# Gate and value products of a gated feed-forward layer by one level of Strassen's scheme

**Profile.** One profiled execution on the slowest core, in us unless ns is written; L12 is line 12 of the kernel. 1 busy time (PEld: TensorE's weight loads), 2 busy tenths in 40 slices (PEclk: granted clock), 3 DMA queues, 4 the chain that ended last, 5 costly groups with the idle time before them and its releaser, 6 DMA issues.

```text
span 1537.4 us, 23921 instructions
## 1 busy us (share of the span) xinstructions
PE 1499.7 (98%) x7626; PEld 1264.3 (82%) x7627; DVE 471.5 (31%) x751; ACT 425.4 (28%) x715; POOL 205.0 (13%) x291
## 2 busy tenths in 40 slices
PE   8999889999899999999999999999999999999998
PEld 8788868888778888878888888888888888888887
DVE  4777712224354242324412112122121121211211
ACT  5554412224344243323321121211212112112121
POOL 3323350110000110321101001010010110100000
PEclk9999799999999999999999999999999999999999
DMA  5663651114263241123310010000100001001000
GB/s 111 164 178 83 213 158 42 49 43 139 71 231 113 85 156 46 52 85 112 92 35 14 7 38 18 28 15 14 35 14 35 14 14 35 14 8 37 5 28 15
DMA packets 97194, 101.74 MB, mean 66 GB/s; under 512 B 41048, under 2 KB 65112, under 8 KB 97120
## 3 DMA queue, kind: packets, MB, share of 16 engines
q1 hardware_dynamic: 85872, 71.60, 15.5%
q0 software_dynamic: 5920, 19.40, 4.4%
q10 hardware_dynamic: 5328, 9.70, 1.7%
HBM read 71.32 MB, written 29.36 MB: 65 GB/s over the span
## 4 chain that ended last, share of the span: by engine, by line
PE 91%; POOL 2%; DVE 2%; issue 2%; ACT 2%; DMA 1%; ACTq 0%; DVEq 0%; POOLq 0%; SPq 0%
PE banks L921 85%; PE banks L1139 2%; PE banks L1128 1%; PE banks L1201 1%; POOL w_lo L591 1%; POOL prob L575 1%; PE banks L983 1%; PE banks L968 0%; ACT prob L782 0%; PE banks L1042 0%; PE banks L1021 0%; ACT xrow L742 0%; DMA orow<-ys,cur_idx 0%; DVE junk L1295 0%; ACT w_hi L830 0%
## 5 line engine op out<-in xcount | busy, mean ns | idle before, releaser
L921 PE MATMUL banks<-xt_hi,gv_hi 128*128 128x512 f32 (+1 forms) x864 | 329.3, 381 | 0.1
L921 PE MATMUL banks<-xt_hi,gv_lo 128*128 128x512 f32 (+1 forms) x864 | 326.4, 378 | 0.0
L921 PE MATMUL banks<-xt_lo,gv_hi 128*128 128x512 f32 (+1 forms) x864 | 326.2, 378 | 0.0
L1555 DVE TENSOR_TENSOR hm<-hm,banks 128x512 f32<-128x512 f32 (+1 forms) x108 | 71.1, 659 | 554.6 <-PE banks L921 554.1
L921 PEld LDWEIGHTS banks<-xt_hi,gv_lo 128*128 128x128 f32 x864 | 162.5, 188 | 30.5
L921 PEld LDWEIGHTS banks<-xt_hi,gv_hi 128*128 128x128 f32 x864 | 162.6, 188 | 30.0 <-issue 0.5
L921 PEld LDWEIGHTS banks<-xt_lo,gv_hi 128*128 128x128 f32 x864 | 162.7, 188 | 29.5
L900 ACT ACTIVATE hm<-banks 128x512 f32<-128x512 f32 (+1 forms) x108 | 62.0, 574 | 361.4 <-PE banks L921 355.1
L921 PE MATMUL banks<-o_hi,ht_hi 128*128 128x512 f32 x408 | 159.1, 390 | 0.9 <-DVE ht_lo L1557 0.8
L921 PE MATMUL banks<-o_lo,ht_hi 128*128 128x512 f32 x408 | 158.9, 389 | 0.0
L921 PE MATMUL banks<-o_hi,ht_lo 128*128 128x512 f32 x408 | 158.8, 389 | 0.0
(11 more groups left out here) (201 smaller groups left out, 1838.4 us busy)
## 6 DMA issues: line engine op xcount, KB each, us to landing
raw_a<-in_moe_w SPq DMA_DIRECT2D x48, 256.0 KB, 4.5
raw_b<-in_moe_w SPq DMA_DIRECT2D x48, 256.0 KB, 5.5
ys<-yrow ACTq DMA_DIRECT2D x37, 256.0 KB
x_in<-in_x SPq DMA_DIRECT2D x32, 256.0 KB, 4.5
w_raw<-in_moe_w SPq DMA_DIRECT2D x32, 256.0 KB, 4.2
x<-xrow SPq DMA_DIRECT2D x32, 256.0 KB, 4.2
out<-orow SPq DMA_DIRECT2D x32, 256.0 KB, 2.3
raw_gv<-in_moe_w_gate SPq DMA_DIRECT2D x10, 256.0 KB
```

The costliest lines, as they stand in the source:

```text
L921: return pe.matmul(o, lhs, rhs, start=start, stop=stop)
L1555: dve.tensor_tensor(hm[:, 0:n * P], hm[:, 0:n * P], bank[1][:, 0:n * P], ALU.mult).then_inc(hmul, 1)
```

**Old kernel.**

- median time of three runs: 1539.25 us
- span of the profiled execution: 1537.4 us
- PE (TensorE) busy: 1499.7 us, 98% of the span
- PEld (weight loads, overlapping): 1264.3 us, 82%
- DVE (VectorE): 471.5 us, 31%
- ACT (ScalarE): 425.4 us, 28%
- POOL (GpSimd): 205.0 us, 13%
- moved by DMA: 101.74 MB, mean 66 GB/s
- share of PE in the chain that ended last: 91%, 85% at the matmul helper's line

**Reference program.**

```python
def _moe2_ref(x, w_gate, w_val, w_out):
    g = x @ w_gate
    silu = g * (1.0 / (1.0 + np.exp(-g)))
    val = x @ w_val
    return (silu * val @ w_out).astype(np.float32)

def reference(**kwargs):
    ...
    attn_out = _attn_ref(**attn_kwargs)                  # [8, 8, 512 + 32, 64]
    x = attn_out.transpose(0, 2, 1, 3).reshape(B * S, H * D)
    x = _moe_ref(x=x, **moe_kwargs)                      # 8 experts, one for each token, 512 -> 1024 -> 512
    return _moe2_ref(x=x, **moe2_kwargs)
```

**Modification.** The tiles are paired, one from each half of a group; the groups have 3, 4, 4, 3 and 3 pairs. For each chunk of hidden columns the gate and value products of a pair are one 2 by 2 block product (halves of the width, gate beside value, two halves of the tokens), which Strassen's scheme in Winograd's form makes of seven products in place of eight. The four sums of weight blocks are formed in the expert stage, one piece with each of tiles 2 to 31, split, and written to DRAM together with the split output weights (`wsp`, `osp`); the feed-forward stage streams them back through three buffers each. The sums of token blocks are formed on the chip. The hidden values of a whole group are kept (`hall`), and the output products follow in 24 passes of their own, twelve for each half of the group's tiles. The next group's pairs are gathered, turned and summed during these passes.

```diff
+    NOP = 7
+    HALF = (3, 4, 4, 3, 3)
+    OFF = (0, 6, 14, 22, 28)
+    NGR = len(HALF)
+    A22, A11, A12, S1, S2, S3, S4 = range(NOP)
+    B22, B11, B21, T1, T2, T3, T4 = range(NOP)
+    PAIR0 = (0, 3, 7, 11, 14, 17)
...
+        wst = [r.new(f"wst{i}", [P, 2, 2, NOP, P], F32R) for i, r in enumerate((f2r, f3r, f1r))]
+        xo_hi = f1r.new("xo_hi", [P, NOP, 2, 4 * P], F32R)
+        xo_lo = f1r.new("xo_lo", [P, NOP, 2, 4 * P], F32R)
+        hall = f1r.new("hall", [P, NF, 2, 4 * P])
+        ht_hi = f1r.new("ht_hi", [P, 2, 4 * P], F32R)
+        ht_lo = f1r.new("ht_lo", [P, 2, 4 * P], F32R)
+        orow = f2r.new("orow", [P, 2, DM])
+        sg1 = f2r.new("sg1", [P, 4 * P])
+        vv1 = f2r.new("vv1", [P, 4 * P])
+        ost = [f3r.new(f"ost{i}", [P, 2, DM], F32R) for i in range(3)]
+        xop = f3r.new("xop", [P, 8, 2, P])
+        yg = f3r.new("yg", [P, 4, DM])
+        p1c = f3r.new("p1c", [P, 4 * P])
+        p5c = f3r.new("p5c", [P, 4 * P])
+        u2b = f3r.new("u2b", [P, 4 * P])
+        u3b = f2r.new("u3b", [P, 4 * P])
...
+        wsp = nc.dram_tensor("wsp", [NF, P, 2, 2, NOP, P], F32, kind="Internal").ap()
+        osp = nc.dram_tensor("osp", [NF, P, 2, DM], F32, kind="Internal").ap()
...
-                step(t, t, 0, t)
-            with eng.Fori(1, NT // 4, 1) as m:
+                step(t, t, 0, t, fixed_pre(t))
+            with eng.Fori(1, 7, 1) as m:
                 t = eng.snap(m * 4)
+                j = eng.snap(m * 2 - 2)
                 for r in range(4):
-                    step(t + r, r, t, r)
+                    step(t + r, r, t, r, ("w", t + (r - 2), j + r // 2, r % 2))
+            for t in range(28, 32):
+                step(t, t % 4, 28, t % 4, fixed_pre(t))
...
+            def load_w(g, j):
+                c = unit(g, j)
+                if c >= 3:
+                    sp.wait_ge(prod, 7 * (c - 2))
+                sp.dma_start(wst[c % 3][:, :, :, :, :].bitcast(F32), wsp[j, :, :, :, :, :]).then_inc(wst_s[c % 3], 16)
+            def step_done(q):
+                of, j = divmod(q, NF)
+                if j < NF - 1:
+                    sp.wait_ge(acc, of * (NF - 1) + j + 1)
+                else:
+                    sp.wait_ge(fin, OFF[of // 2] + (of % 2 + 1) * HALF[of // 2])
+            def load_o(g, k):
+                q = pas(g, 0, k)
+                if q >= 3:
+                    step_done(q - 3)
+                sp.dma_start(ost[q % 3][:, :, :].bitcast(F32), osp[k % NF, :, :, :]).then_inc(ost_s[q % 3], 16)
...
+            sp.wait_ge(w_low, HC * (E - 1))
+            sp.wait_ge(pre_st, 32 * 30)
+            load_w(0, 0)
+            load_w(0, 1)
+            sp.wait_ge(yg_s[0], 16)
+            load_w(0, 2)
+            for k in range(3):
+                load_o(0, k)
+            for g in range(NGR):
+                if g:
+                    store(g - 1, 1)
+                for j in range(3, NF):
+                    load_w(g, j)
+                if g:
+                    for k in range(3):
+                        load_o(g, k)
+                for k in range(3, 2 * NF):
+                    load_o(g, k)
+                    if k == 5 and g + 1 < NGR:
+                        for j in range(3):
+                            load_w(g + 1, j)
+                    if k == NF + 3:
+                        store(g, 0)
+            store(NGR - 1, 1)
...
+            def pre_load(kind, v, j, kt=None):
+                if kind == "w":
+                    for a, src in ((0, wv_v), (2, wg_v)):
+                        act.dma_start(pre[:, a:a + 2, :],
+                                      src[:, :, kt, bass.ds(j, 1), :].rearrange("p a j f -> p a (j f)")
+                                      ).then_inc(pre_in, 16)
+                else:
+                    for a in range(2):
+                        act.dma_start(pre[:, 4 * a:4 * a + 4, :].rearrange("p s f -> p (s f)"),
+                                      wo_v[:, 2 * j + a, :]).then_inc(pre_in, 16)
+            def pre_store(kind, v, j, kt=None):
+                act.wait_ge(pre_lo, v + 1)
+                for h in range(2):
+                    if kind == "w":
+                        act.dma_start(wsp[bass.ds(j, 1), :, kt, h, :, :].rearrange("j p s f -> p (j s) f"),
+                                      pre_hl[:, h, 0:NOP, :].bitcast(F32)).then_inc(pre_st, 16)
+                    else:
+                        act.dma_start(osp[2 * j:2 * j + 2, :, h, :].rearrange("j p f -> p j f"),
+                                      pre_hl[:, h, :, :].rearrange("p (j s) f -> p j (s f)", j=2).bitcast(F32)).then_inc(pre_st, 16)
+            def pre_high(kind, v, j, kt=None):
+                if not fixed(v, 0):
+                    act.wait_ge(pre_st, v * 32)
+                if kind == "w":
+                    act.wait_ge(pre_s, v * 4 - 4)
+                    act.activation(pre_hl[:, 0, 0:NOP, :], pre[:, 1:8, :], ACT.Copy).then_inc(pre_hi, 1)
+                else:
+                    act.wait_ge(pre_in, v * 32 + 32)
+                    act.activation(pre_hl[:, 0, :, :], pre[:, :, :], ACT.Copy).then_inc(pre_hi, 1)
...
+            def out_copy(g, hf):
+                n = HALF[g]
                 for i in range(n):
...
+                    m = OFF[g] + hf * n + i
+                    act.wait_ge(fin, m + 1)
+                    if m >= 2:
+                        act.wait_ge(out_s[m % 2], 16 * (m // 2))
+                    act.activation(orow[:, m % 2, :], bank[4 * hf + i][:, :], ACT.Copy).then_inc(o_sb, 1)
...
+            def hidden_high(g, k):
+                q, n = pas(g, 0, k), HALF[g] * P
+                act.wait_ge(h_s[k // NF], unit(g, k % NF) + 1)
+                if q >= 2:
+                    step_done(q - 2)
+                act.activation(ht_hi[:, q % 2, 0:n], hall[:, k % NF, k // NF, 0:n], ACT.Copy).then_inc(hh_s, 1)
...
+            def products(g, j):
+                c, n = unit(g, j), HALF[g] * P
+                s0 = c % 2 * 4
+                def product(to, wop, xop_, start):
+                    for kt in range(2):
+                        for h, x_ in ((0, xo_hi), (0, xo_lo), (1, xo_hi)):
+                            m = pe.matmul(bank[s0 + to][:, 0:n], wst[c % 3][:, kt, h, wop, :], x_[:, xop_, kt, 0:n],
+                                          start=start and kt == 0 and h == 0 and x_ is xo_hi,
+                                          stop=kt == 1 and h == 1, skip_group_check=not start)
+                    m.then_inc(prod, 1)
+                pe.wait_ge(wst_s[c % 3], 16 * (c // 3 + 1))
+                if j == 0:
+                    pe.wait_ge(xo_l, PAIR0[g + 1])
+                if g and j < 2:
+                    pe.wait_ge(o_sb, OFF[g] - HALF[g - 1] * (1 - j))
+                if c >= 2:
+                    pe.wait_ge(sg1_s, c - 1)
+                product(0, A11, B11, True)
+                if c >= 2:
+                    pe.wait_ge(u2_s, c - 1)
+                product(1, S2, T2, True)
+                if c >= 2:
+                    pe.wait_ge(v1_s, c - 1)
+                product(3, S3, T3, True)
+                pe.wait_ge(p1_s, c + 1)
+                product(0, A12, B21, False)
+                if c >= 2:
+                    pe.wait_ge(g2_s, c - 1)
+                product(2, S1, T1, True)
+                pe.wait_ge(u3_s, c + 1)
+                product(3, A22, T4, False)
+                pe.wait_ge(p5_s, c + 1)
+                product(2, S4, B22, False)
+            def add_out(g, k):
+                q, n, hf, j = pas(g, 0, k), HALF[g], k // NF, k % NF
+                if j == 0:
+                    pe.wait_ge(g2_s, unit(g, 10 + hf) + 1)
+                    if hf and g + 1 < NGR:
+                        pe.wait_ge(ft_sb, 2 * PAIR0[g + 2])
+                pe.wait_ge(hl_s, q + 1)
+                pe.wait_ge(ost_s[q % 3], 16 * (q // 3 + 1))
+                for i in range(n):
+                    for h_, w_ in ((ht_hi, 0), (ht_hi, 1), (ht_lo, 0)):
+                        m = mm(bank[4 * hf + i][:, :], h_[:, q % 2, i * P:(i + 1) * P], ost[q % 3][:, w_, :],
+                               j == 0 and h_ is ht_hi and w_ == 0, j == NF - 1 and h_ is ht_lo)
+                    if j == NF - 1:
+                        m.then_inc(fin, 1)
+                    elif i == n - 1:
+                        m.then_inc(acc, 1)
+            for g in range(NGR):
                 for j in range(NF):
-                    c = g * NF + j
-                    if fixed(g, 0):
-                        if j < 2:
-                            pe.wait_ge(w_pool, HC + 4)
-                        else:
-                            pe.wait_ge(fw_lo, 2 * (j - 1))
-                    if j == 0:
-                        pe.wait_ge(fx_lo, g * NI + NI)
-                    if not fixed(c, 0):
-                        pe.wait_ge(silu_s, c)
-                    for a, sig in ((0, g_ps), (1, v_ps)):
-                        if a == 1 and not fixed(c, 0):
-                            pe.wait_ge(hmul, c)
```

(191 more changed lines are left out.)

267 lines of the change are left out of this document (88 added, 179 removed).

**Forecast.** TensorE was taken to bound the feed-forward stage; 83 us of traffic and waits in against 67 us of products out, plus a few for a lowered clock, gave 1558 us, range 1515 to 1600 us.

**Outcome.** The edit cost 8.9% of the run time.

The changed kernel took a median of 1676.49 us in four runs (1673.13 to 1683.96); the kernel before took 1539.74 us beside it. The ratio is 1.0895, 95% interval 1.0868 to 1.0922: 137 us slower. The range given was 1515 to 1600 us.

A forecast was written before the change was run, and what follows sets the result against it.

The forecast's parts named there:

- The products: Feed-forward stage: gate and value matmuls fall from about 560 us to about 493 us by Strassen, so 67 us leave.
- The stop behind the burst of loads: Output halves, sixth pass: three 1.8 MB loads queue ahead of the next pass's load; TensorE idles about 11 us, four times: 44 us.
- the way to the other side: DMA queue moves 400 GB/s or more, burst costs little, other waits hide in slack: about 1510 us; chance of faster 0.28.
- The other waits of the output halves: Output halves, besides the burst: 15 us for copying finished rows, about 6 us for turning the next group's pairs.
- The wait at the copying of finished rows: Middle of every output half: ScalarE's copies wait for two buffers' store, the next load held behind: 3 us, five times, 15 us.
- "a few" us for the clock: Whole kernel: a few us more for a clock lowered by TensorE's idle stretches.
- the queue, the copies and the pairs: Output halves: 44 us for the load burst, 15 us for copying finished rows, about 6 us for turning the next group's pairs.
- The first group's chain: Before the first product: the first group's longer chain of gather, turn, sums, high and low parts costs about 8 us.
- The weight sums in the expert stage: Expert stage: copies and subtractions of about 1.0 and 1.2 us on engines that feed TensorE cost about 10 us.

**Why the forecast was wrong.**

The direction was right and the time 118 us too low. The main cause of the loss is the preparation of the weight sums in the expert stage, which made that stage 72 us longer (472.5 to 544.9 us), together with the stops of the output halves, and not the products themselves. The forecast had put that preparation at 10 us: about 62 of the 118 us are this one term.

**The products: right.** The forecast had the gate and value products fall from 560 to 493 us, by counting matmuls and interpolating 0.174 us for 384 columns. The five product halves took 494.0 us at 0.173 us a matmul, with less than 5 us of idle time among them. Strassen's scheme gave what it should, about 66 us.

**The stop behind the burst of loads: right in mechanism and size, the size by luck in part.** The forecast had three weight loads queued ahead of the next pass's load stop TensorE for about 11 us in four groups, 44 us. The stops were 12.6, 11.3, 10.9 and 10.3 us, 45 us. With the loads issued one by one at later passes the kernel took 1655.8 us, 21 us less. But the forecast had 5.5 MB at 300 GB/s, 17 to 18 us, and in the first group the queues moved 8.2 MB at 401 GB/s in 20.4 us, the DMA engines busy throughout, since loads of passes and gathers went with the burst; TensorE had work for 7.9 us of that. The rate was too low and the bytes too few, and the two errors nearly cancel. So the way to the other side, that a queue of 400 GB/s or more makes the burst cost little, did not come about either: the queue had that rate, and the burst still cost 45 us. The Trainium skill, "DMA: Bandwidth & Descriptors", section "Two DMAs through the same engine are not ordered", says that descriptors within one queue of one DMA engine start in order; the trace agrees as far as landings tell, the pass load issued at 873.3 us landed at 891.7 us, behind the last big load at 890.5 us.

**The other waits of the output halves: too small.** The wait at the copying of finished rows was put at 3 us, five times, and was 4.3 to 5.2 us, 24 us in all. And "a few" us for the clock was far too little: behind these stops TensorE stayed at the lower level of its clock for 3 to 6 us, where three matmuls took 1.28 us and not 0.69 us, and the granted clock of the output halves was 0.87 to 0.93. In all the time outside the products grew by about 106 us from the first product on (857.4 minus about 560 before, 897.8 minus 494.0 after). Idle time of TensorE in the output halves is 81 us of that, and most of the other 25 us is matmuls at the lower level. The forecast had 65 us for the queue, the copies and the pairs.

**The first group's chain: 8 us forecast, 21 us measured.** From the last expert matmul to the first product it went from 15.1 to 36.3 us. The second pair's two gathers landed 6.9 and 8.7 us after their issue, where the first pair's took 3.3 and 3.5 us; from 744.9 us on a weight load and three pass loads were on the way beside them, and whether these are the reason was not tried. Then each pair passes two copies, four sums of 0.42 us, a high part of 1.70 us and a low part of at least 2.02 us over 1792 columns, and as there is one set of buffers for the sums, the third pair's copies waited for the second pair's low part: some 7 us a pair. The granted clock there was 0.81, and most turns took 1.1 us in place of 0.65.

**The weight sums in the expert stage: the step that failed.** The forecast priced the pieces (the sums of weight blocks, formed and split between the tiles) by their operations of about 1.0 and 1.2 us and took 10 us for all; they cost 72 us, about 48 of idle time of TensorE and 24 of matmuls at the lower level of its clock (granted 0.94 in place of 0.99). Their arithmetic is indeed cheap: with nearly all of it left out, once the two causes below had been mended, the stage fell by only 7 us. The rest is order and code on two engines that feed TensorE with little to spare:

- *Code.* ScalarE's loop over four tiles, with the pieces in it, was fetched again at each of five returns, and ScalarE stood still for 7.6 to 8.3 us there; the tiles behind the returns took 18 to 23 us in place of 12.2 us. With its loop written for two tiles a pass, and nothing else changed, the kernel took 1648.6 us, 28 us less, and the clusters on the instruction queue were gone. The Trainium skill, "Runtime: NRT & Kernel Launch", section "Instruction fetch mechanics", says that a taken branch whose target isn't in the current window of code waits for a fetch; the trace agrees, with 5.1 us from the branch at 498.66 us to the sequencer's next record, and packets on the instruction queue inside it. But the kernel before with eight tiles a pass, whose code was fetched again as well, took 1540.2 us, unchanged. So in these runs the refetch was paid only where the engine had no slack left; that the pieces had taken it is the reading of the two runs together.
- *Order.* In common tiles VectorE waited for ScalarE's high part of a piece, its copy of finished rows stood behind that, and ScalarE's hidden rows behind the copy. With that copy ahead of the low part, and the stores of the pieces behind the hidden rows, common tiles went from about 13.2 back to 12.2 to 12.6 us, and the stage from 517 to 507 us; the kernel took 1638.2 us. Moving the stores alone had brought nothing (1651.9 us against 1648.6 us).
- *Changes of expert.* After both, and with the arithmetic out, the stage was 500.4 us and the kernel took 1632.3 us; that stage is still 28 us over 472.5 us. The long tiles are those where an expert's weights are split. There VectorE waits for the piece's load, 3.27 us in one case and 24 us in seven, ahead of those weights' low parts. That these waits are the 28 us is argued from the trace and not shown; the transfers beside those of the expert weights, and the four issues a tile on ScalarE, stay open as its rivals.

So +72 in the expert stage, +21 on the way to the first product, and +40 behind it (-66 of products, +106 of waits and clock) make 134 us. A saving of 66 us stood against losses of 200 us, of which the forecast had seen 83 us.

**What to carry to other kernels.**

Work that is put on engines "with time to spare" has to be priced by its place in their fixed order: list what stands behind each new wait on ScalarE and VectorE, and whether TensorE gets its next operand from there. Look at the length of a loop's code when something is added to it, and at the instruction queue's packets afterwards; a shorter loop body is a cheap test. A prefetch of several megabytes in the queue that also feeds the next step needs a reserve as long as the prefetch takes, and a product that saves matmuls but makes weights stream has to pay for every stop twice, once idle and once at the lower clock.

**What was not expected of the hardware.**

- The refetch of a loop's code shows as idle time of the engine with the releaser "issue" (7.6 to 8.3 us at a return), and on the instruction queue as clusters of packets: 61 in place of 22 over the program, and 36 with the short loop.
- The same kind of still time, 6.83 us, in the kernel before with a longer loop cost the program nothing (ratio 1.0009, 0.9994 to 1.0023).
- Loads with 14 KB in a row for each partition followed each other at about 390 GB/s (1.8 MB in 4.3 to 5.1 us), with the DMA engines busy throughout; a load of 512 KB took 4.5 us from issue to landing in the median, and 18.4 us behind the three big ones.
- A stop of TensorE of 10 to 13 us was followed by 3 to 5 us at half speed, 1.28 us for three matmuls of 512 columns in place of 0.69 us.
